# Square sums folded to 64 partitions and added up in one matmul

## What was changed

The squares of partitions 64 to 127 are written to partitions 0 to 63 of two other tiles (one is `rinv`, which is free then, the other is new). GpSimd adds the four quarters in three additions on 64 partitions. The high part of the sum is kept on partitions 0 to 63 of one tile and the low part on 64 to 127, and one matmul with ones sums all 128.

```diff
--- before.py
+++ after.py
@@ -14,6 +14,7 @@
 P = 128
 TOKENS, D = 6016, 256
 DC = D // P
+HALF = P // 2
 FF1, FF2 = 2048, 1536
 F1, F2 = FF1 // P, FF2 // P
 
@@ -136,9 +137,11 @@
 
         y = sbuf("y", [P, DC, TILE])
         y_sq = sbuf("y_sq", [P, DC, TILE])
-        ss_hi = sbuf("ss_hi", [P, TILE], F32R)
-        ss_lo = sbuf("ss_lo", [P, TILE], F32R)
+        ss_split = sbuf("ss_split", [P, TILE], F32R)
+        ss_hi, ss_lo = ss_split[0:HALF, :], ss_split[HALF:P, :]
+        y_fold = sbuf("y_fold", [HALF, TILE])
         rinv = sbuf("rinv", [P, TILE])
+        upper_sq = [rinv[0:HALF, :], y_fold[:, :]]
         minus_half_mean, rms = y_sq[:, 0, :], y_sq[:, 1, :]
 
         bank = [ctx.enter_context(nc.psum_tensor(f"bank{i}", [P, TILE], F32)) for i in range(BANKS)]
@@ -308,10 +311,16 @@
 
             def rms_sums(t):
                 w = width(t)
-                pool.wait_ge(y_squared, t + 1)
-                pool.tensor_tensor(y_sq[:, 0, 0:w], y_sq[:, 0, 0:w], y_sq[:, 1, 0:w], ALU.add).then_inc(ss_summed, 1)
+                total = y_sq[0:HALF, 0, 0:w]
+                pool.wait_ge(y_squared, 3 * t + 1)
+                pool.tensor_tensor(total, total, y_sq[0:HALF, 1, 0:w], ALU.add).then_inc(ss_summed, 1)
+                for c in range(DC):
+                    pool.wait_ge(y_squared, 3 * t + c + 2)
+                    pool.wait_ge(ss_summed, 3 * t + c + 1)
+                    pool.tensor_tensor(total, total, upper_sq[c][:, 0:w], ALU.add).then_inc(ss_summed, 1)
                 pool.wait_ge(ss_hi_done, t + 1)
-                pool.tensor_tensor(ss_lo[:, 0:w], y_sq[:, 0, 0:w], f32(ss_hi[:, 0:w]), ALU.subtract).then_inc(ss_lo_done, 1)
+                pool.tensor_tensor(ss_lo[:, 0:w], total, f32(ss_hi[:, 0:w]), ALU.subtract).then_inc(ss_lo_done, 1)
+                pool.wait_ge(ss_lo_done, t + 1)
 
             def normalise(t):
 
@@ -449,12 +458,16 @@
             def y_square(t):
                 w = width(t)
                 act.wait_ge(y_copied, t + 1)
-                act.activation(y_sq[:, :, 0:w], y[:, :, 0:w], ACT.Square).then_inc(y_squared, 1)
+                act.activation(y_sq[0:HALF, :, 0:w], y[0:HALF, :, 0:w], ACT.Square).then_inc(y_squared, 1)
+                if not known(t, 1):
+                    act.wait_ge(x_normalised, DC * t)
+                for c in range(DC):
+                    act.activation(upper_sq[c][:, 0:w], y[HALF:P, c, 0:w], ACT.Square).then_inc(y_squared, 1)
 
             def ss_high(t):
                 w = width(t)
-                act.wait_ge(ss_summed, t + 1)
-                act.activation(ss_hi[:, 0:w], y_sq[:, 0, 0:w], ACT.Copy).then_inc(ss_hi_done, 1)
+                act.wait_ge(ss_summed, 3 * (t + 1))
+                act.activation(ss_hi[:, 0:w], y_sq[0:HALF, 0, 0:w], ACT.Copy).then_inc(ss_hi_done, 1)
 
             def root(t, buf):
 
@@ -803,8 +816,7 @@
                 w = width(t)
                 out = y_psum[:, buf, 0, 0:w]
                 pe.wait_ge(ss_lo_done, t + 1)
-                pe.matmul(out, ones_r[:, :], ss_hi[:, 0:w], start=True, stop=False)
-                pe.matmul(out, ones_r[:, :], ss_lo[:, 0:w], start=False, stop=True).then_inc(ss_total, 1)
+                pe.matmul(out, ones_r[:, :], ss_split[:, 0:w], start=True, stop=True).then_inc(ss_total, 1)
 
             def tile1(t, buf, last=False):
                 for f in range(F1):
```

## The program it belongs to

```python
def _moe_ref(x, w_in, w_out):
    h = np.maximum(x @ w_in, 0.0)
    return (h * h @ w_out).astype(np.float32)

def _moe2_ref(x, w_gate, w_val, w_out, rms_g):
    rms = np.sqrt(np.mean(x * x, axis=-1, keepdims=True) + 1e-06)
    xn = x / rms * rms_g
    g = xn @ w_gate
    silu = g * (1.0 / (1.0 + np.exp(-g)))
    val = xn @ w_val
    return (silu * val @ w_out).astype(np.float32)
```

## Where the time went without the edit

| what | value |
|---|---|
| time, median of 3 runs | 1169.67 us (1169.61 to 1169.95) |
| profiled execution, its time | 1172.43 us |
| profiled execution, its span | 1170.6 us |
| TensorE busy | 1154.4 us, 99% |
| VectorE, ScalarE, GpSimd busy | 55%, 45%, 21% |
| chain that ended last | TensorE 95%, VectorE 2%, ScalarE 1%, DMA 1% |
| granted TensorE clock | 1.00 of full speed from 90 us on |
| first matmul of the square sum, first and last start | 132.7 and 628.3 us |
| GpSimd's low part, first and last start | 122.5 and 612.7 us |
| TensorE's waits between 131 and 640 us | 5, all for `hidden_lo` of VectorE, 5.5 us |

### Profiler output for the unedited kernel

How to read it: one execution, slowest core, us unless ns; L and a number is a source line. 1 busy time by engine, 2 the same in 40 slices (tenths; PEclk the granted TensorE clock), 3 DMA queues, 4 the chain that set the end, 5 groups by cost and what they waited for, 6 DMA issues and landing times.

```text
span 1170.6 us, 14452 instructions
## 1 busy us (share of the span) xinstructions
PE 1154.4 (99%) x5166; PEld 965.0 (82%) x5166; DVE 645.8 (55%) x759; ACT 531.4 (45%) x816; POOL 242.9 (21%) x175
## 2 busy tenths in 40 slices
PE   7999999999999999999999999999999999999998
PEld 6888877877888888888988888888888888888888
DVE  5775889879678578577754333333333333333333
ACT  5665554655655655655644333333333333333332
POOL 0100556455144144143222100000000000000000
PEclk9999999999999999999999999999999999999999
DMA  9710021121010010010010200101001010000000
GB/s 352 267 41 1 1 77 35 43 77 31 6 36 17 20 36 15 21 32 14 24 37 1 68 21 17 37 1 36 17 19 36 0 36 11 25 31 0 18 19 14
DMA packets 20239, 46.49 MB, mean 40 GB/s; under 512 B 1760, under 2 KB 3040, under 8 KB 19936
## 3 DMA queue, kind: packets, MB, share of 16 engines
q1 hardware_dynamic: 20192, 45.88, 11.3%
HBM read 33.56 MB, written 12.32 MB: 39 GB/s over the span
## 4 chain that ended last, share of the span: by engine, by line
PE 95%; DVE 2%; ACT 1%; DMA 1%; issue 0%; SPq 0%; DVEq 0%
PE bank L685 18%; PE bank L686 18%; PE bank L687 18%; PE y_psum L685 13%; PE y_psum L686 13%; PE y_psum L687 13%; PE bank L692 3%; DVE hidden L620 1%; DVE hidden_lo L623 1%; DMA qk_raw<-k 1%; ACT act_out L425 0%; PE y_psum L806 0%; PE y_psum L807 0%; ACT hidden_hi L429 0%; DVE wo_hi L639 0%
## 5 line engine op out<-in xcount | busy, mean ns | idle before, releaser
L623 DVE TENSOR_TENSOR hidden_lo<-hidden,hidden_hi 128x512 fp32r<-128x512 f32 (+1 forms) x336 | 270.0, 804 | 119.1 <-ACT hidden_hi L439 110.9
L685 PE MATMUL y_psum<-hidden_hi,wo_hi 128*128 128x512 f32 (+1 forms) x672 | 259.4, 386 | 5.5 <-DVE hidden_lo L623 5.5
L687 PE MATMUL y_psum<-hidden_hi,wo_lo 128*128 128x512 f32 (+1 forms) x672 | 258.5, 385 | 0.0
L686 PE MATMUL y_psum<-hidden_lo,wo_hi 128*128 128x512 f32 (+1 forms) x672 | 258.5, 385 | 0.0
L620 DVE TENSOR_TENSOR hidden<-act_out 128x512 f32<-128x512 f32 (+1 forms) x192 | 182.5, 951 | 117.5 <-ACT act_out L425 117.4
L620 DVE TENSOR_TENSOR hidden<-bank,act_out 128x512 f32<-128x512 f32 (+1 forms) x144 | 97.8, 679 | 264.1 <-PE bank L687 260.0
L425 ACT ACTIVATE act_out<-bank 128x512 f32<-128x512 f32 (+1 forms) x192 | 113.2, 590 | 224.3 <-PE bank L687 210.3
L439 ACT ACTIVATE hidden_hi<-hidden 128x512 fp32r<-128x512 f32 (+1 forms) x144 | 89.7, 623 | 224.8 <-DVE hidden L620 224.8
L306 POOL TENSOR_TENSOR x_lo<-x_raw,x_hi 128x512 fp32r<-128x512 f32 (+1 forms) x48 | 65.0, 1376 | 537.4 <-ACT x_hi L397 530.8
L685 PEld LDWEIGHTS y_psum<-hidden_hi,wo_hi 128*128 128x128 f32 x672 | 126.1, 188 | 32.7 <-DVE hidden_lo L623 8.3
L436 ACT ACTIVATE act_out<-bank 128x512 f32<-128x512 f32 (+1 forms) x144 | 84.9, 589 | 147.9 <-PE bank L687 147.9
(11 more groups left out here) (98 smaller groups left out, 1198.8 us busy)
## 6 DMA issues: line engine op xcount, KB each, us to landing
qk_raw<-q SPq DMA_DIRECT2D x11, 512.0 KB, 6.6
qk_raw<-k SPq DMA_DIRECT2D x11, 512.0 KB, 8.7
x_raw<-vT SPq DMA_DIRECT2D x11, 512.0 KB, 4.6
normalised_x<-y SPq DMA_DIRECT2D x11, 512.0 KB, 3.1
x_raw<-normalised_x SPq DMA_DIRECT2D x11, 512.0 KB, 4.2
outT<-y SPq DMA_DIRECT2D x11, 512.0 KB, 3.1
win_raw<-w_in SPq DMA_DIRECT2D x4, 512.0 KB, 8.4
qk_raw<-w_out SPq DMA_DIRECT2D x2, 1024.0 KB, 11.4
```

Of the source, the lines that this page charges most:

```text
L623: dve.tensor_tensor(hidden_lo[:, f % SLOTS, 0:w], hidden[:, f % 2, 0:w], f32(hidden_hi[:, f % SLOTS, 0:w]), ALU.subtract).then_inc(hidden_ ...
L685: pe.matmul(out, left[0], right[0], start=start, stop=False)
L686: pe.matmul(out, left[0], right[1], start=False, stop=False)
L687: return pe.matmul(out, left[1], right[0], start=False, stop=stop)
```

## Timing with the edit

The edit cost 0.51% of the run time.

The changed kernel takes 1175.99 us (median of 5 runs, 1174.95 to 1177.64) against 1169.86 us of the kernel before, timed beside it. The ratio is 1.0051, with a 95% interval from 1.0038 to 1.0065: slower by 0.5%, about 6.1 us.

What follows compares the result with a forecast made beforehand. TensorE was taken to set the pace in the first feed-forward stage. 1169.7 - 2.7 (matmuls) + 0.9 (lost savings) + 0.7 (longer waits) = 1168.6 us, stated as 1168.5, 8 times in 10 between 1166.9 and 1170.4.

Steps and rivals of the forecast that it cites:

- What one matmul saves: First feed-forward stage, TensorE: one matmul replacing the square sum's pair saves about 0.23 us a tile, at most 2.7 us.
- Four savings lost in the early tiles: Four tiles preparing weight pieces: TensorE already waits for VectorE, so four of twelve savings, 0.9 us, are lost.
- ScalarE's squares cost nothing by themselves: Square sum: ScalarE gains two short squares, some 1.1 us, counted as work beside the path.
- GpSimd work pushed into the saturated stretch: Early tiles, where VectorE is never idle: added GpSimd work lengthens each wait 0 to 0.4 us, 0.7 us in all.
- Elsewhere VectorE idles over 1 us a step and absorbs it: Outside the saturated stretch: VectorE's idle time, over 1 us a step, absorbs the slowing by GpSimd; nothing added.
- The strongest way to a slower end: GpSimd stretches VectorE 1.2 us per early tile, 0.4 us in eight others: 1175.9 us; slower by over 0.2%: 0.08.

## Review

### Why the prediction was wrong

The forecast was 1168.5 us, a little faster than 1169.7. The kernel came out at 1176.0 us, 6.1 us slower than the kernel before beside it and outside the range of 1166.9 to 1170.4. A tile's period below is the time from the first addition of its square sum to that of the next tile.

**The main cause.** The added GpSimd additions slow VectorE in the tiles that also split weight pieces, where VectorE has no time to spare; TensorE's waits at the end of tiles 1 to 3 grow from 1.67, 1.45 and 1.45 to 1.92, 1.92 and 1.91 us, and after waits of that length its granted clock falls to half for about 3 us. Two additions alone, put into the kernel before, gave 1176.6 us with waits of 1.87 to 1.92 us and the same half clock; matmuls put into the waits kept the clock at full and took the changed kernel from 1176.0 to 1172.4 us. By the periods of the tiles, the clock costs 4.5 us (tiles 1 to 3: 1.6, 1.6 and 1.35) and VectorE's lateness 2.7 us in tiles 1 to 4.

**What one matmul saves: right.** The forecast said 0.23 us a tile. Tiles 5 to 10 became 0.24 or 0.25 us shorter each, 1.5 us in sum.

**Four savings lost in the early tiles: not contradicted, but not shown by itself.** The forecast was that they go into the waits, since VectorE's chain there starts before the square sum's matmul. TensorE still waits for VectorE at the end of each of these tiles, so the matmul can save nothing there; no run had the one matmul without the added work. With the fold left out of these four tiles alone the kernel took 1169.4 us and its periods were 0.9 us shorter in sum than before, with it 6.4 us longer.

**ScalarE's squares cost nothing by themselves: right.** Alone in the kernel before they gave 1170.4 us, a ratio of 0.9999. With the additions they delay VectorE's step 4, and the early tiles are 0.13 to 0.24 us longer than with the additions alone.

**"GpSimd work pushed into the saturated stretch should lengthen each early wait by 0 to 0.4 us, 0.7 us in all": the step that failed.** Its direction and place were right. The size of the lateness was too small: it measured 0.5 to 0.8 us a tile, 2.7 us in all. The forecast counted the work shifted into the stretch without idle time, from step 6 on, and took steps 4 and 5 as absorbed; the trace shows both of them filled, three operations of 0.7 to 0.9 us stretched to 1.7 to 1.8 us. And a longer wait was priced at its own length alone: what it does to TensorE's clock stood in the sum at nothing, and that was the largest part of the loss, 4.5 us. The granted clock was read as full from 90 us on in the profile before and taken as given, though 1.67 us of idle time, which it stood, was close to the 1.9 us which it did not.

**"Elsewhere VectorE idles over 1 us a step and absorbs it": right for the full tiles, wrong for the last.** The last tile has 384 columns and shorter steps; there TensorE waits 0.61 us at step 4 for VectorE, which it did not before, and the period is 0.68 us longer:

```profile
570.68 0.44 PE L698 MATMUL y_psum<-hidden_hi,wo_hi 128*128 128x384 f32 x1 [0.61 <-DVE hidden_lo L636]
```

Neither the additions nor the squares alone did this (41.98 and 41.97 us against 41.98). The trace shows both at work: step 4 starts later, and the operations behind it are slowed.

**The strongest way to a slower end, 1175.9 us, met the 1176.0 us by luck.** It assumed 1.2 us of VectorE delay in each early tile and 0.4 us in each of the eight others; six of the others gained, and most of the early loss was the clock.

### What to carry to other kernels

Before work is moved to an engine that slows another when both run, look for the stretch where that neighbour is already the one waited for, and count slack there, not on average. A wait of TensorE can cost more than its own length: check whether the granted clock survives a wait of that size somewhere in the trace, and price a longer one with the half-speed matmuls behind it.

### What the runs showed of the hardware

A VectorE `tensor_tensor` (two SBUF inputs) that started while a GpSimd `tensor_tensor` ran did not slow down by a share: it ended about 0.55 us after that one did, whatever was left of it. In the trace of the changed kernel from 100 to 560 us this holds for all 113 of them, with 0.22 to 1.78 us left; most lie in tiles with idle time to absorb it. Of thirteen that began inside GpSimd's scaling of a weight piece, a `tensor_scalar`, eight were held up likewise and five took their usual 0.68 us. The Trainium skill says in "SBUF — State Buffer", section "SBUF: two separate sides", that VectorE and GpSimd have one pair of ports in common, and that a VectorE operation with two SBUF inputs and a GpSimd operation that reads SBUF exclude each other there: whichever starts first holds the pair for its whole instruction, and the other is blocked. The 113 agree with that.

Halving the partitions of a GpSimd addition saved nothing: the first addition of a sum takes 1.28 us for 64 partitions in tiles 5 to 10 after, and 1.28 or 1.29 us for 128 before, both of 512 columns. So the fold of two chunks into one half is paid in full, once per added instruction.

TensorE's clock fell after waits of 1.87 to 1.92 us, six times out of six (three in the changed kernel, three with the additions alone), and did not after waits of 1.44 to 1.68 us, nine times out of nine (the kernel before, the squares alone, and the fold left out of the early tiles). Behind such a wait the slow matmuls began after 0 to 1.05 us. What lies between 1.68 and 1.87 us was not tried, nor what else decides it. The Trainium skill, "TensorE: Matmul & The Clock Gate", section "What's actually happening", knows two states, 1.2 and 2.4 GHz; the granted clock of 0.50 to 0.52 in the slow stretches and 1.00 elsewhere agrees.
